# Attention with two mixture-of-experts layers: each step's masks one group of preparing work later

## The edit

The counts that `fill` takes at each place of a step are changed on VectorE and ScalarE, and the order within each stream stays. On VectorE the units move ahead of the step's masks: tangents and the first half's phases before the masks of step 0, the second half's phases and the levels before those of step 1, four products before those of step 2. No unit is left between `add` and `update` in steps 0 to 2. On ScalarE the squares and the first half's waves now come before the key copies of step 0, the second half's waves and the first decays before those of step 1. Three packing transfers of the last chunk are issued one step earlier.

```diff
@@ ScalarE
             for s in range(STEPS):
-                first, second, third, fourth = ((2, 0, 0, 0), (2, 3, 5, 0), (0, 2, 2, 2), (0, 2, 4, 0))[s % B]
+                first, second, third, fourth = ((7, 0, 0, 0), (5, 0, 2, 0), (0, 0, 2, 2), (0, 2, 4, 0))[s % B]
                 if s < STEPS - B:
                     fill(first)
+                    if s == STEPS - B - 2:
+                        act.wait_ge(ev("rows_ready"), B * (NC - 2))
+                        act.wait_ge(ev("products"), 4 * (2 * (NC - 1)) + 4)
+                        for dst, src in blocks_of(NC - 1, 0, 3)[:SHARED]:
+                            act.dma_start(dst, src).then_inc(ev("packed0"), 16)
                     take_keys(s, 0)
                     take_keys(s, 1)
                     fill(second)
-                if s == STEPS - B - 1:
-                    act.wait_ge(ev("rows_ready"), B * (NC - 2))
-                    act.wait_ge(ev("products"), 4 * (2 * (NC - 1)) + 4)
-                    for dst, src in blocks_of(NC - 1, 0, 3)[:SHARED]:
-                        act.dma_start(dst, src).then_inc(ev("packed0"), 16)
                 if s >= 1:
                     take_rows(s - 1)
@@ VectorE
             for s in range(STEPS):
-                first, second, third = ((4, 0, 4), (0, 4, 2), (0, 2, 2), (0, 4, 0))[s % B]
+                first, second, third = ((8, 0, 0), (6, 0, 0), (4, 0, 2), (0, 2, 0))[s % B]
                 if s < STEPS - B:
                     fill(first)
```

## What the kernel has to compute

```python
for t in range(S):                       # B, H, S, D = 4, 8, 768, 48
    S_re, S_im = ar*S_re - ai*S_im + k_t v_t^T, ar*S_im + ai*S_re   # a_t, its magnitude capped at 0.999
    y[t] = q_t . S_re
x = y as 3072 rows of 384
x = moe(x)                               # 8 experts, capacity 384 rows, relu, D=384, F=1024
out = moe2(x)                            # routed by argmax, skip decided by x @ w_skip > 0
```

## Baseline

| what | value |
|---|---|
| time, median of 3 runs | 829.61 us (828.38 to 830.53) |
| the profiled execution | 830.04 us, span 828.3 us |
| busy, share of the span | PE 87%, DVE 56%, ACT 38%, POOL 26% |
| chunks in which the change acts | about 48 to 232 us of the span |

### Profiler output for the unedited kernel

How to read it: one execution, slowest core, us unless ns; L and a number is a source line. 1 busy time by engine, 2 the same in 40 slices (tenths; PEclk the granted TensorE clock), 3 DMA queues, 4 the chain that set the end, 5 groups by cost and what they waited for, 6 DMA issues and landing times.

```text
span 828.3 us, 13963 instructions
## 1 busy us (share of the span) xinstructions
PE 717.0 (87%) x4958; PEld 540.0 (65%) x4958; DVE 462.6 (56%) x1202; ACT 313.0 (38%) x583; POOL 217.1 (26%) x278
## 2 busy tenths in 40 slices
PE   0078979888986329999999999999999999999997
PEld 0067879878976225656666666666667777777875
DVE  6979999999964784666666666642224300000000
ACT  7888897979612001121212121212222222222221
POOL 1254575656070010111111111112623210000000
PEclk9997999999988557999999999999999999999999
DMA  9294868667472050505151414254337999999891
GB/s 335 49 281 113 259 157 281 147 220 172 158 171 59 1 182 1 181 30 181 32 178 42 169 61 150 81 206 135 131 112 248 329 394 338 330 323 316 305 311 34
DMA packets 93096, 149.17 MB, mean 180 GB/s; under 512 B 21781, under 2 KB 70577, under 8 KB 92272
## 3 DMA queue, kind: packets, MB, share of 16 engines
q1 hardware_dynamic: 65584, 116.12, 41.6%
q0 software_dynamic: 11328, 23.80, 9.8%
q10 hardware_dynamic: 16128, 8.52, 3.6%
HBM read 112.58 MB, written 19.93 MB: 160 GB/s over the span
## 4 chain that ended last, share of the span: by engine, by line
PE 63%; DVE 22%; DMA 5%; issue 5%; ACT 3%; SPq 1%; ACTq 1%; DVEq 0%; POOLq 0%
PE bank L1001 16%; PE bank L1014 15%; PE bank L1119 9%; PE bank L1128 8%; DMA arena<-sorted 3%; PE bank L952 3%; DVE arena L1204 3%; PE bank L884 3%; DVE arena L1236 2%; DVE arena L1288 2%; PE bank L1038 2%; DVE arena L1274 2%; DVE arena L1220 1%; DVE arena L1210 1%; PE bank L990 1%
## 5 line engine op out<-in xcount | busy, mean ns | idle before, releaser
L1001 PE MATMUL bank<-arena 128*128 128x384 f32 x384 | 139.5, 508 | 0.7 <-ACT arena L724 0.7
L1014 PE MATMUL bank<-arena 128*128 128x384 f32 x384 | 137.3, 494 | 0.0
L884 PE MATMUL bank<-arena 96*128 96x224 f32 (+1 forms) x384 | 90.7, 401 | 17.5 <-DVE arena L1288 7.8
L1001 PEld LDWEIGHTS bank<-arena 128*128 128x128 f32 x384 | 70.2, 194 | 42.2 <-issue 5.9
L1119 PEld LDWEIGHTS bank<-arena 128*128 128x128 f32 x816 | 94.1, 192 | 5.0 <-ACT arena L791 0.5
L884 PEld LDWEIGHTS bank<-arena 96*128 96x128 f32 x384 | 80.8, 230 | 22.4 <-issue 15.9
L1119 PE MATMUL bank<-arena 128*128 128x128 f32 x816 | 94.7, 275 | 0.3 <-ACT arena L791 0.3
L1700 DVE SCALAR_TENSOR_TENSOR arena<-bank,arena 128x384 f32<-128x384 f32 x17 | 10.5, 617 | 149.4 <-PE bank L1128 149.4
L1128 PE MATMUL bank<-arena 128*128 128x384 f32 x272 | 93.4, 486 | 0.0
L429 POOL DMA_DIRECT2D arena<-arena x129 | 71.5, 568 | 80.6 <-DVE arena L1236 78.0
L1014 PEld LDWEIGHTS bank<-arena 128*128 128x128 f32 x384 | 68.0, 190 | 34.2
(11 more groups left out here) (276 smaller groups left out, 1084.4 us busy)
## 6 DMA issues: line engine op xcount, KB each, us to landing
arena<-in_moe_w SPq DMA_DIRECT2D x50, 1536.0 KB, 7.9
arena<-arena POOLq DMA_DIRECT2D x47, 144.0 KB, 3.4
arena<-arena SPq DMA_DIRECT2D x46, 144.0 KB, 3.5
arena<-in_v SPq DMA_DIRECT2D x6, 1024.0 KB, 9.2
arena<-in_a_re SPq DMA_DIRECT2D x12, 384.0 KB, 4.0
arena<-in_a_im SPq DMA_DIRECT2D x12, 384.0 KB, 5.1
arena<-in_q SPq DMA_DIRECT2D x12, 384.0 KB, 5.8
arena<-in_k SPq DMA_DIRECT2D x12, 384.0 KB, 6.5
```

The costliest lines, as they stand in the source:

```text
L884: mm = pe.matmul(bank[i][:, to:to + width], keys[p][0:SD, j * KW + e * P:j * KW + (e + 1) * P], queries[p][0:SD, from_:from_ + width], sta ...
L1001: mm = pe.matmul(pP[f % 2][:, 0:CAP], w1_sb[p][:, kt * FF + f * P:kt * FF + (f + 1) * P], xeT[p][:, kt * CAP:(kt + 1) * CAP], start=(kt == ...
L1014: mm = pe.matmul((pY, pKV)[m % 2][:, 0:DM], hT[p][:, f * CAP + t * P:f * CAP + (t + 1) * P], w2_sb[p][:, f * DM:(f + 1) * DM], start=(f == ...
```

## On the chip

The edit cost 3.5% of the run time.

The changed kernel takes 857.73 us against 829.0 us: ratio 1.0353, 95% interval 1.0325 to 1.0382. The forecast was 838 us, with a range to 848 us: the direction was right and the size was not.

What follows compares the result with a forecast made beforehand. The prediction took VectorE to bound the attention chunks. New waiting of 10 to 13 us, against about 2 us from earlier products and some phases in the idle start, made about 9 us slower: 838 us, range 826 to 848.

Steps and rivals of the forecast that it cites:

- VectorE sets the pace: In the attention chunks VectorE is busy 37.55 of 38.10 us; a change without new work can save little there.
- TensorE starts step 1's scores about 7 us later: In each chunk, late key copies of step 0 on ScalarE delay these TensorE scores by about 7 us.
- Both causes that were named: Ahead of step 0's key copies on ScalarE: three wave passes (2.7 us), and squares needing GpSimd's log steps.
- Two terms on the way: Masks of step 0 placed 3.58 us later, behind the first phase group; step 1's scores at low clock, 4.95 us.
- this costs VectorE 2 to 3 us a chunk, in the state's add and update: New VectorE waiting for outer and rows of step 0, 2 to 3 us per chunk, times four or five.
- some 9 us of work between the masks of step 0 and those of step 1: VectorE work available before it needs TensorE's delayed scores of step 1, some 9 us.
- 10 to 13 us: Total new VectorE waiting over four or five chunks, 10 to 13 us.
- The two savings: Set against the new waiting: about 2 us from earlier products, and some phases done in the first chunk's idle start.
- Earlier products: Products made earlier save about 2 us before the last chunk.
- VectorE's idle start: In the first chunk, some phases are done while VectorE would be idle; no separate size given.

## Looking back

### Why the prediction was right in direction and wrong in size

**Main cause.** VectorE had no slack: in a chunk of 38.10 us it was busy for 37.55 us, and every wait or longer instruction on it lengthens the chunk. The change gave it both. In the four middle chunks, which grew from 152.31 to 177.12 us, its idle time grew by 16.09 us and its busy time by 8.72 us. The largest item is a wait that was not there before: VectorE takes the logits of an earlier step at the end of each step, and for that it needs ScalarE's copy of x. It waited 13.3 us for that copy in four chunks. Before, VectorE had preparing units between the masks of a step and these logits, and the copy, which ScalarE makes behind the same masks, had ended by then: in step 0 of the chunk read, 2.7 us after the masks' start, with VectorE there after 7.2 us. The change moved the units ahead of the masks, so that VectorE came after 2.4 us, and put squares and waves ahead of the copy, which ended after 4.1 us. With VectorE's half of the change alone, and with ScalarE's alone, the wait was there as well, 15.1 and 24.3 us in three chunks. With the logits taken one step later the kernel took 841.46 us instead of 857.73, so 16.3 of the 28.7 us came back; the same edit on the kernel before gave 828.87 against 827.99 us, nothing.

**That VectorE sets the pace: right.** So was the conclusion that an order without new work can save next to nothing on it.

**That TensorE starts step 1's scores about 7 us later: right.** The forecast put the key copies of step 0 about 14.2 us after the tangents; they came after 14.4 us, and the scores 8.1 us later than before, relative to the tangents. Both causes that were named are in the trace: waves ahead of the copies, and squares that wait for GpSimd's log steps (the second square stood for 1.51 us, until 0.08 us after those adds had ended; the profile names no releaser). Two terms on the way were too small: the masks of step 0 came 12.0 us after the tangents, where the forecast had 9.2, and the scores then took 6.09 us, where it had 4.95.

**That this costs VectorE 2 to 3 us a chunk, in the state's add and update: the step that failed.** From TensorE's delay the forecast went straight to a wait of VectorE on TensorE (for the outer products and rows of step 0). That wait was 0.2 us in four chunks. TensorE sat idle for 9.44 us in a chunk and then caught up; the masks of step 1 came 3.6 us after their scores had ended. The forecast gave VectorE some 9 us of work between the masks of step 0 and those of step 1; it took 11.4 us in that chunk, of which 1.77 us were a wait for x and 1.58 us longer level scans, and behind them TensorE's delay was hidden. The waits that arose were on ScalarE: 13.3 us for the copy of x and 5.1 us for the angles that the phases need. The forecast asked neither what VectorE's moved units had covered at their old place nor what else stands behind the moved passes in ScalarE's program. In place of 10 to 13 us, the four chunks lost 24.81 us. That the direction came out right is in part luck: the kernel became slower by waits and longer instructions that the forecast did not have.

**What had no term at all: longer instructions.** The rounding of the phases (L1208) went from 4.5 to 9.6 us in four chunks and the level scans (L1221) from 15.4 to 20.1 us; the state update got 2.8 us back. The rounding at 186.99 us took 1.85 us while GpSimd's log-step adds ran, from 183.65 to 188.42 us; with the logits a step later, the adds ended at 181.62 us and the rounding at 183.29 us took 0.56 us. The Trainium skill says of this, on the page "SBUF — State Buffer", section "Who interferes with whom", that a VectorE instruction in a mode that uses both ports contends with GpSimd for a shared pair, and that whichever issues first holds the pair while the other is fully blocked. The pair 0.56 and 1.85 us agrees, and the long rounding ended 0.42 us after the adds; that it runs in such a mode no run here shows.

The level scans took 5.02 us beside GpSimd's magnitude add and 3.45 us in the last prepared chunk, where no add runs. Their overlap is older than the change: in the kernel before, the add bore it in such a chunk (5.32 us, against 1.82 us for the other half's add at 174.29 us) and the scans took 3.44 us; after, the scans took 5.02 us and the add 3.15 us. The state update, too, took 2.03 us before, at 168.63 us beside GpSimd's log-step adds, and 0.59 us after, when those adds were over. So the change brought no new work; it shifted which instruction pays for an overlap, onto VectorE's scans and rounding. Why the scans pay now and did not before stays open: in both cases the one recorded first, by some 0.25 us, took longer, and no run moved or removed the add.

**The two savings: one was there, the other does not show.** Earlier products were to save about 2 us before the last chunk. TensorE's wait of 3.30 us for the packed products at that chunk's first scores is indeed gone. The 2.07 us by which the last stretch became shorter are no measure of it, because the change moved four units of phases out of that stretch; measured from tangents on, it became 4.42 us longer. In the first chunk the phases were to fill VectorE's idle start. They began at 53.11 us in place of 55.14, but waited 2.12 us for the angles, and the first masks came 5.24 us later. From its tangents to the next, that first chunk went from 41.52 to 42.00 us, while the three behind it grew by 6.85 to 7.75 us each.

**The first explanations after the result fell too.** Putting step 0's key copies back on ScalarE alone shortened TensorE's idle time from 9.44 to 7.20 us and made the kernel slower, 873.98 us: ScalarE then waited 5.23 us for the late masks, and the copy of x came later still. VectorE's half of the change alone took 900.35 us, ScalarE's half alone 925.12 us. That the two engines wait for each other in one closed ring through ScalarE's logarithms was also too neat: with the logarithms moved out of it the time was 856.67 us.

**What stays open.** The other 12 to 13 us are not pinned down by a run. With the wait for x gone, in a run of 845.06 us, the four chunks were still 16.04 us longer than before: 3.55 us of longer busy time and 12.49 us of more idle time, of which 11.1 us was the wait for the angles. Putting step 0 of each chunk back on both engines (849.29 and 850.44 us) took that wait away and gave some 8 us, but kept the longer instructions, so the parts do not add up one by one.

### What to carry to other kernels

Where two engines run their programs in order and feed each other, ask of a moved unit what it had covered at its old place, and what now stands behind it, down to a 0.2 us reduction on the full engine that comes too early for its input. Idle time that grows on an engine with slack, here TensorE's, says little; count the waits and the lengths of instructions on the engine that is full. And when half of a paired change is put back, expect a new wait, not half the loss.

### What the runs showed of the hardware

The same instruction of VectorE on the same shape took 0.56 us, or 1.85 to 2.00 us while GpSimd's adds ran. Of a pair of VectorE scans and a GpSimd add that overlapped, the scans took 3.44 us and the add 5.32 us in one order, 5.02 and 3.15 us in another. A new order of instructions changed VectorE's busy time by 8.72 us in 152 us without one instruction added: the time of an instruction on VectorE is no constant that a sum can carry over to another schedule.
